# Bilinear gate products: 12 block products of 2 x 256 tokens by Strassen's scheme with 11, in three rounds of four f blocks

**Trace summary.** The page is one execution under the profiler, slowest core; times in us unless marked ns, Lnnn a source line. Parts: engine busy times, 40 slices in busy tenths (PEclk is TensorE's granted clock), DMA queues, the critical chain, the costliest instruction groups (busy, mean ns, idle before and its releaser), DMA issues.

```text
span 577.0 us, 10698 instructions
## 1 busy us (share of the span) xinstructions
PE 537.4 (93%) x3959; PEld 489.3 (85%) x3960; DVE 373.1 (65%) x924; ACT 296.7 (51%) x705; POOL 51.1 (9%) x63
## 2 busy tenths in 40 slices
PE   1659997899999989999999999999999999999996
PEld 0327765699999989999999998888888888999996
DVE  5999999978888897988888876443321221222221
ACT  5656556865555667788777764433232121322322
POOL 1000000002121151000000000530020000200101
PEclk9877898999999989999999999999999999999999
DMA  8999032599322146666776649620010000100000
GB/s 312 286 390 340 17 123 79 177 236 300 83 73 74 33 128 213 244 195 218 257 259 210 228 126 62 160 83 0 1 55 1 0 1 0 57 1 1 28 1 27
DMA packets 46324, 73.31 MB, mean 127 GB/s; under 512 B 16521, under 2 KB 38793, under 8 KB 45385
## 3 DMA queue, kind: packets, MB, share of 16 engines
q1 hardware_dynamic: 44360, 67.97, 38.4%
q0 software_dynamic: 1920, 4.75, 2.6%
HBM read 55.76 MB, written 16.97 MB: 126 GB/s over the span
## 4 chain that ended last, share of the span: by engine, by line
PE 74%; DVE 18%; DMA 4%; ACT 2%; issue 1%; POOL 0%; SPq 0%; DVEq 0%; POOLq 0%; ACTq 0%
PE psum L1394 26%; PE psum L1364 13%; PE psum L1131 11%; PE psum L1188 11%; DVE region L372 4%; PE psum L908 4%; DMA region<-x_rows 3%; PE psum L709 3%; PE psum L859 3%; DVE region L377 3%; PE psum L910 2%; DVE region L425 2%; DVE queries L425 1%; DVE region L336 1%; DVE region L438 1%
## 5 line engine op out<-in xcount | busy, mean ns | idle before, releaser
L1409 DVE TENSOR_TENSOR ga<-ga,psum 128x512 f32<-128x512 f32 (+1 forms) x48 | 26.6, 554 | 124.4 <-PE psum L1394 124.4
L1413 ACT ACTIVATE gh<-ga 128x512 fp32r<-128x512 f32 (+1 forms) x48 | 25.2, 525 | 83.3 <-DVE ga L1409 83.3
L1407 ACT ACTIVATE ga<-psum 128x512 f32<-128x512 f32 (+1 forms) x48 | 23.6, 491 | 73.5 <-PE psum L1394 73.4
L1131 PE MATMUL psum<-xh,w1h 128*128 128x224 f32 x192 | 53.5, 279 | 1.6 <-DVE xl L1014 1.6
L1188 PE MATMUL psum<-hh,w2h 128*128 128x224 f32 x192 | 53.7, 280 | 0.0
L1131 PE MATMUL psum<-xl,w1h 128*128 128x224 f32 x192 | 53.5, 278 | 0.0
L1131 PE MATMUL psum<-xh,w1l 128*128 128x224 f32 x192 | 53.4, 278 | 0.0
L1188 PE MATMUL psum<-hh,w2l 128*128 128x224 f32 x192 | 52.6, 274 | 0.0
L1188 PE MATMUL psum<-hl,w2h 128*128 128x224 f32 x192 | 52.6, 274 | 0.0
L1394 PE MATMUL psum<-yh,wah 128*128 128x512 f32 (+1 forms) x144 | 48.8, 339 | 0.0
L1394 PE MATMUL psum<-yl,wah 128*128 128x512 f32 (+1 forms) x144 | 48.8, 339 | 0.0
(11 more groups left out here) (200 smaller groups left out, 1466.9 us busy)
## 6 DMA issues: line engine op xcount, KB each, us to landing
raw<-w SPq DMA_DIRECT2D x14, 1536.0 KB, 6.6
sorted_x<-region SPq DMA_DIRECT2D x8, 579.0 KB, 14.5
queries<-qk SPq DMA_DIRECT2D x4, 1152.0 KB, 25.0
xrow<-sorted_x SPq DMA_DIRECT2D x7, 579.0 KB, 6.8
region<-x_rows SPq DMA_DIRECT2D x14, 288.0 KB, 3.5
queries<-w SPq DMA_DIRECT2D x2, 1536.0 KB, 15.2
x_rows<-region SPq DMA_DIRECT2D x5, 576.0 KB, 3.5
region<-a SPq DMA_DIRECT2D x2, 1152.0 KB, 9.3
```

The source lines that it names most:

```text
L1131: m = nc.tensor.matmul(bank[HB0 + f % 4][:, 0:cols], wx[:, c, f * P:(f + 1) * P], xx[:, c, 0:cols], start=c == 0 and i == 0, stop=c == KC ...
L1407: m = act.done(ss.activation(x, ba[:, 0:w], ACT.Copy))
L1409: m = dve.done(tt(x, x, bb[:, 0:w], ALU.mult))
L1413: m = act.done(ss.activation(h_, x, ACT.Copy))
```

**Old kernel.**

| what | before |
| --- | --- |
| time, median of 3 runs (lowest to highest) | 578.24 us (578.06 to 579.7) |
| span of the profiled execution | 577.0 us |
| TensorE busy | 537.4 us (93%) |
| VectorE busy | 373.1 us (65%) |
| ScalarE busy | 296.7 us (51%) |
| GpSimd busy | 51.1 us (9%) |
| share of the chain that ended last: gate matmuls (L1394), output matmuls (L1364) | 26%, 13% |

**Computes.**

```python
def _moe2_ref(x, w_a, w_b, w_out):      # x 1536 x 384, w_a and w_b 384 x 1536, w_out 1536 x 384
    a = x @ w_a
    b = x @ w_b
    return (a * b @ w_out).astype(np.float32)
```

**Patch.** Per item, 2 x 2 blocks (halves of 256 tokens against model blocks 0 and 1) are multiplied by a Strassen scheme, and model block 2 is merged into it: 11 block products of 256 tokens, each in three passes, in place of 12. So the weights of an f are nine blocks of 128 columns, five of them sums that GpSimd builds (`weights_sum`), and the tokens of a tile are ten blocks of 256, six of them sums (`columns_sum`); both are split into high and low part after the sums are taken. The expert stage leaves `y` unsplit. The product of an item puts the four results together from four banks: one copy on ScalarE and five operations on VectorE, then the split of the product. The PSUM banks of the gates are used by every item, those of the item before too. Weights are kept for five f at a time; the items go in three rounds (r) of four f, each through all three tiles of 512 tokens, and the output blocks go to SBUF (over `y`) between rounds: copied in the first, added in the second, scaled, added and scattered in the third.

```diff
@@ -95,6 +95,10 @@
     YB = 4
     GF = 2
     TT = 512
+    HT = TT // 2
+    NWC = 9
+    NWS = 5
+    NXC = 10
     ctx = ExitStack()
...
@@ -1058,12 +1061,16 @@
             load1(1)
 
 
-        yh = sb("yh", [P, KC, PADN], F32R, at=ctx)
-        yl = sb("yl", [P, KC, PADN], F32R, at=ctx)
+        y = sb("y", [P, KC, PADN], F32, at=ctx)
         NG = NF2 // GF
         GA = KC * GF * P
         GO = GF * DM
-        extra = sb("raw2", [P, 2 * GA + GO], F32, at=ctx)
+        NTT = N // TT
+        assert KC == 3 and KC * F >= 2 * GA + GO and 2 * HT == TT and KC * P == DM
...
@@ -1228,10 +1233,11 @@
             m_y = []
             for c in range(KC):
                 act.wait(m_p[c])
-                m = act.done(ss.activation(yh[:, c, bass.ds(at_act, CAP)], bank[YB0 + c][:, 0:CAP], ACT.Copy))
-                dve.wait(m)
-                m_y.append(dve.done(tt(yl[:, c, bass.ds(at_dve, CAP)], bank[YB0 + c][:, 0:CAP],
-                                       z32(yh[:, c, bass.ds(at_dve, CAP)]), ALU.subtract)))
+                m_y.append(act.done(ss.activation(y[:, c, bass.ds(at_act, CAP)], bank[YB0 + c][:, 0:CAP], ACT.Copy)))
+                if last and c == 1:
+                    columns_high(0, 1)
+                    columns_sum(0, 0, dve, m_y[1])
+                    columns_high(0, 0)
...
             sp.dma_start(r[:, 2 * GA:2 * GA + GO].rearrange("p (f n) -> p f n", f=GF),
                          wo.rearrange("(f p) n -> p f n", p=P)[:, i * GF:(i + 1) * GF, :]).then_inc(s_g[i % NRING], 16)
 
+        def two(x, at0, at1, n_):
+
+            return bass.AP(tensor=x.tensor, offset=x.offset + at0, ap=[x.ap[0], [at1 - at0, 2], [1, n_]])
+
+        def y_at(t, c, half):
+            return c * PADN + t * TT + half * HT
+
+        def y_pair(t, b0, b1):
+            return two(y[:, 0, 0:1], y_at(t, *b0), y_at(t, *b1), HT)
+
+        def columns_sum(t, k_, q_, *marks):
+
+            in0, in1, op = {0: (((1, 0), (0, 1)), ((0, 0), (1, 1)), ALU.subtract),
+                            3: (((1, 0), (0, 0)), ((1, 1), (0, 1)), ALU.add),
+                            4: (((2, 0), (0, 0)), ((2, 1), (1, 1)), ALU.add)}[k_]
+            i = X_SUM[k_]
+            q_.wait(*marks)
+            if t:
+                q_.wait(m_xl[t - 1, k_])
+            e = {id(dve): vv, id(pool): g}[id(q_)]
+            m_xs[t, k_] = q_.done(e.tensor_tensor(xsum[i][:], y_pair(t, *in0), y_pair(t, *in1), op))
+
+        def columns_from(t, k_):
+            return xsum[X_SUM[k_]][:] if k_ in X_SUM else y_pair(t, *{1: ((0, 0), (1, 1)), 2: ((2, 0), (2, 1))}[k_])
+
+        def columns_high(t, k_, *marks):
+
+            act.wait(*marks)
+            if k_ in X_SUM:
+                act.wait(m_xs[t, k_])
+            m_xh[t, k_] = act.done(ss.activation(xch[t][:, 2 * k_:2 * k_ + 2, :], columns_from(t, k_), ACT.Copy))
+
+        def columns_low(t, k_):
+
+            dve.wait(m_xh[t, k_])
+            at = slice(2 * k_, 2 * k_ + 2)
+            m_xl[t, k_] = dve.done(tt(xcl[t][:, at, :], columns_from(t, k_), z32(xch[t][:, at, :]), ALU.subtract))
+
+        def raw_ab(f):
+            r = ring[f // GF % NRING]
+            return r[:, f % GF * P:f % GF * P + 1], [k_ * GA + c * GF * P for k_ in range(2) for c in range(KC)]
+
+        def weights_sum(f):
+
+            x, (a0, a1, a2, b0, b1, b2) = raw_ab(f)
+            w = wsum[f % 2]
+            if f % GF == 0:
+                g.wait_ge(s_g[f // GF % NRING], 48 * (f // GF // NRING + 1))
+            if f >= 2:
+                pool.wait(m_w[f - 2])
+            pool.done(g.tensor_tensor(w[:, 0:2, :], two(x, b0, a0, P), two(x, b1, a1, P), ALU.add))
+            pool.done(g.tensor_tensor(w[:, 2:4, :], two(x, a1, b0, P), two(x, b1, a0, P), ALU.subtract))
+            m_ws[f] = pool.done(g.tensor_tensor(w[:, 4, :], two(x, a0, a0, P)[:, 0], two(x, b1, b1, P)[:, 0], ALU.add))
+
+        def weights_split(f):
+
+            x, (a0, a1, a2, b0, b1, b2) = raw_ab(f)
+            if f % GF == 0:
+                nc.scalar.wait_ge(s_g[f // GF % NRING], 48 * (f // GF // NRING + 1))
+            if f >= NWS:
+                act.wait(m_free_w[f - NWS])
+            h_, l_ = lazy["wch"][:, f % NWS], lazy["wcl"][:, f % NWS]
+            split(h_[:, 0:2], l_[:, 0:2], two(x, b1, a0, P))
+            split(h_[:, 2:4], l_[:, 2:4], two(x, b2, a2, P))
+            act.wait(m_ws[f])
+            m_w[f] = split(h_[:, 4:NWC], l_[:, 4:NWC], wsum[f % 2][:])
+
+        def split_o(f):
+            r = ring[f // GF % NRING][:, 2 * GA:2 * GA + GO].rearrange("p (f n) -> p f n", f=GF)
+            if f >= NWS:
+                act.wait(m_free_o[f - NWS])
+            m_wo[f] = split(lazy["woh"][:, f % NWS, :], lazy["wol"][:, f % NWS, :], r[:, f % GF, :])
+
+        def prepare(f):
+            weights_split(f)
+            split_o(f)
+            if f % GF == GF - 1 and f // GF + NRING < NG:
+                sp_wait(m_wo[f])
+                load_group(f // GF + NRING)
+
         w1_marks, row_marks = [m_w1], [None]
         m_w2 = hidden(0, m_x0, True)
         sp_wait(m_w2)
...
         def begin_bilinear():
 
             for f in range(GF):
-                split_ab(f)
-
-        load_group(0)
+                weights_sum(f)
+                prepare(f)
+
         trip(E - 2, False)
-        for i in range(1, NRING):
-            load_group(i)
         s_kept = sem("s_kept")
         sp.dma_start(kept_tags, sorted_x[:, 0:CAP, DM:ROW]).then_inc(s_kept, 16)
...
-        for n_ in ("wah", "wal", "wbh", "wbl"):
-            lazy[n_] = sb(n_, [P, NF2, KC, P], F32R, at=bl, side="right")
+        for n_ in ("wch", "wcl"):
+            lazy[n_] = sb(n_, [P, NWS, NWC, P], F32R, at=bl, side="right")
+        for n_ in ("woh", "wol"):
...
         m_y = outputs(E - 1, True)
+        columns_low(0, 1)
+        columns_low(0, 0)
+        columns_sum(0, 4, pool, m_y[KC - 1])
+        columns_high(0, 2)
+        columns_sum(0, 3, dve)
+        columns_low(0, 2)
+        columns_high(0, 3)
+        columns_low(0, 3)
+        columns_high(0, 4)
+        columns_low(0, 4)
         kept, fst = total[:, :, 0], total[:, :, 2]
         dve.wait(m_at)
...
+        for f in range(GF, 2 * GF):
+            weights_sum(f)
+        for k_ in (0, 3, 4):
+            columns_sum(1, k_, pool)
+        pool.wait(m_source)
         g.wait_ge(s_kept, 16)
         for i in range(NT):
...
@@ -1333,103 +1425,161 @@
                                  bounds_check=E * CAP - 1, oob_is_err=False).then_inc(s_tag, 16)
         exp_l.close()
         with bl:
-            for n_ in ("woh", "wol"):
-                lazy[n_] = sb(n_, [P, NF2, DM], F32R, at=bl)
-            wah, wal, wbh, wbl, woh, wol = (lazy[n_] for n_ in ("wah", "wal", "wbh", "wbl", "woh", "wol"))
-            ga = [sb(f"ga{i}", [P, TT], F32, at=bl) for i in range(2)]
+            for t in range(1, NTT):
+                for x, n_ in ((xch, "xch"), (xcl, "xcl")):
+                    x.append(sb(f"{n_}{t}", [P, NXC, HT], F32R, at=bl))
+            wch, wcl, woh, wol = (lazy[n_] for n_ in ("wch", "wcl", "woh", "wol"))
             GB3 = 3
             gh, gl = ([sb(f"{n_}{i}", [P, TT], F32R, at=bl) for i in range(GB3)] for n_ in ("gh", "gl"))
             NS = TT // P
+            FR = 4
+            NR = NF2 // FR
+            assert NF2 % FR == 0 and NWS > FR
             os_ = [raw[0][:, i * DM:(i + 1) * DM] for i in range(NS)]
             s_out = [sem(f"s_out{i}") for i in range(NS)]
             act.wait((pe, pe.n, False))
             dve.wait((pe, pe.n, False))
 
-            TILES = [(i * TT, TT) for i in range(N // TT - 1)] + [(N - TT, TT // 2), (N - TT // 2, TT // 2)]
-            items = [(t, f) for t in range(len(TILES)) for f in range(NF2)]
+            items = [(r, t, f) for r in range(NR) for t in range(NTT) for f in range(r * FR, (r + 1) * FR)]
             LASTI = len(items) - 1
...
+            m_cross, m_right, m_left, m_prod_g, m_g, m_used, m_end, m_gone, m_part = ({} for _ in range(9))
+            A22, A11, A23, A13, A2, A1, A12, A21, AD = range(NWC)
+            BP, BQ, BR, BD = bank[0], bank[1], bank[2], bank[3]
+
+            def product(k, o, pairs):
+
+                r, t, f = items[k]
+                passes = [(w_, i, j, x) for n_, (w_, x) in enumerate(pairs) for i, j in ((0, 0), (1, 0), (0, 1))]
+                for n_, (w_, i, j, x) in enumerate(passes):
+                    if r == 0:
+                        pe.wait((m_xh, m_xl)[j][t, x // 2])
+                    m = nc.tensor.matmul(o, (wch, wcl)[i][:, f % NWS, w_, :], (xch, xcl)[j][t][:, x, :],
+                                         start=n_ == 0, stop=n_ == len(passes) - 1)
                 return m
 
...
+            def gates(k):
+                r, t, f = items[k]
...
+                    pe.wait(m_w[f])
+                if k:
+                    pe.wait(m_right[k - 1])
+                product(k, BP[:, 0:HT], [(A22, 0)])
+                product(k, BP[:, HT:TT], [(A11, 1)])
+                if k:
```

(197 more changed lines are left out.)

**Predicted.** TensorE was taken to set the pace, waiting for nothing before; 12 us saved on its matmuls against about 15 us of stalls behind VectorE's added work gave +3 us: 581 us, range 572 to 590 us.

**Outcome.** The edit cost 4.7% of the run time.

The change made the kernel slower: 604.23 us (median of 4 runs, 603.87 to 606.9) against 578.97 us of the kernel before beside it, a ratio of 1.047 (95% interval 1.044 to 1.050). Nearly all of it, 24.8 us, lies in the bilinear layer: from its first gate matmul to the end of its last output matmul the kernel before takes 227.0 us (345.35 to 572.3 us), the changed one 251.8 us (345.86 to 597.6 us).

A forecast was written before the change was run, and what follows sets the result against it.

The forecast's parts named there:

- 15 us of losses: Bilinear layer: TensorE stalls behind VectorE's splits, the start and the tail without narrow last tiles cost together about 15 us.
- forecast pace of 5.95 us: TensorE, per item of 512 tokens: 3.86 us of gate matmuls and 2.09 us of output matmuls, when it waits for nothing.
- Eleven products save 12 us of TensorE: Gate matmuls: 33 passes of 256 columns take 3.86 us in place of 4.19, 0.33 us less an item, 12 us over 36.
- The splits ahead of the low part make TensorE wait: VectorE queue: splits add about 2.5 us; one such item stalls TensorE 0.4 us, each further in a row about 1.2 us.
- VectorE's operations at the durations of the kernel before: VectorE in the items: 0.69 us per operation of 512 columns, 0.55 us for 384, 0.47 us from one to the next.
- The start at 6 us: Items 0 and 1: splits together with column splits and a late start of the first gates cost 6 us.
- The other side, 572 us: Splits slip into VectorE's idle time, only first items stall: 12 us saved less 6 us; chance of over 0.3% faster 0.30.
- The chance of slower, 0.55: Whole kernel: chance 0.55 that the change makes it slower by over 0.3%, against 0.15 within 0.3%.

**Why the prediction was wrong.**

**The main cause.** The kernel lost 25.3 us because weights and columns are prepared (summed and split) inside the rounds, on a VectorE that the new product already fills for about 4 us of an item's 6, and TensorE waits for it. In the layer the changed kernel took 251.8 us. Two parts of that were taken away one by one. Taking the low part of the product ahead of the splits, which changes the order alone, made it 239.0 us (591.2 us for the whole kernel). Leaving out the sums on GpSimd, which lengthen VectorE's operations, made it 239.6 us. Both together made it 231.5 us (583.8 us), and leaving out all preparation 219.1 us (572.2 us, one run; the kernel before took 577.6 us beside it). Of the last 12.4 us, TensorE's waits make 6.4 (11.3 against 4.9 us), and about 4 come from reading the columns of tile 0 in every item, which ran faster (5.89 against 6.05 us an item). That is no effect of preparation: with everything prepared the 6.05 us stand even in the last items, when all preparation is done. So preparation costs about 29 us in the layer (an estimate, 32.7 less 4), and without it the change would be worth only a few us.

**The losses, added up.** The prediction set 12 us saved on TensorE against 15 us of losses. At the forecast pace of 5.95 us an item the layer would take 214.2 us, 12.8 less than the 227.0 us before; the changed kernel took 251.8 us, so the losses were 37.6 us:

| items (0 to 35) | forecast loss, us | measured loss, us |
| --- | --- | --- |
| 0 to 3 | 6 | 14.5 |
| 4 to 9 | 2 | 5.6 |
| 10 to 12 | 3 | 4.0 |
| 13 to 21 | 0.4 | 4.2 |
| 22 to 25 | 3 | 6.5 |
| 26 to the end | 1 | 2.7 |

**Eleven products save 12 us of TensorE: the mechanism held, the size was too large.** A group of 33 gate matmuls was forecast at 3.86 us from a distance of 0.117 us between matmuls of 256 columns. It took 3.96 us in the items of tiles 1 and 2, and such an item 6.05 us in place of 5.95 us, 2.4 us over 24 of them. With preparation left out the layer was 7.9 us shorter than before, not 12, with 4.9 us of waits in it and with the faster columns of tile 0; without those some 4 us would be left of the 7.9.

**The splits ahead of the low part make TensorE wait: right.** Forecast were 2.5 us between the high and the low part; in item 12 they were 2.5 us (447.17 to 449.66 us). With GpSimd's sums out of the way, moving the low part ahead of them took 8.1 us off the layer, which shows it. The waits that follow were undersized: VectorE's cycle was forecast at 7.1 us in a run of such items and was 7.82 us, TensorE waited 0.65, 2.4 and 1.6 us for the low parts of items 10 to 12, and items 22 to 25, forecast to lose 3 us, lost 6.5 us. In these, 3.1 us are waits at the step from the second to the third round, for a part that VectorE adds and for the operations queued behind it; they stayed when the low part came first.

**VectorE's operations at the durations of the kernel before: this step failed.** The prediction took 0.69 us for 512 columns and 0.55 us for 384. These hold as long as GpSimd is idle. GpSimd's new sums start as soon as the last split has freed their buffer, which is just when the low part runs, and it took 1.2 us there. Operations of 512 columns that read PSUM stayed at 0.68 to 0.69 us beside the sums. Those with both inputs in SBUF were lengthened, and so were small copies and casts; without GpSimd's sums the low part was back at 0.69 us. The Trainium skill, "SBUF — State Buffer", section "Who interferes with whom", has it that a VectorE instruction with two SBUF inputs contends with a GpSimd instruction that reads SBUF, and that one with at most one SBUF input, outside the two-port modes, does not. For the tensor operations these traces agree. By the same section copies, casts and tensor-scalar operations can run in a two-port mode and then contend; the one-input copy of 7 columns took 0.70 us here against 0.16 us, but in which mode it ran no trace shows.

**The start at 6 us: this step was the largest miss.** Items 0 to 3 lost 14.5 us against the pace of TensorE (36.2 against 21.7 us). Nine small operations for the row numbers stand in VectorE's queue ahead of the first product. They took 1.6 us in the kernel before and 5.5 us here under GpSimd's sums, with slowed column sums ahead of them. TensorE stood still for 5.2 us, and then ran the next 8 us at 0.53 and 0.61 of full clock. The prediction had priced neither the contention nor the clock. Without GpSimd's sums, and with the low part first, items 0 to 3 took 26.2 us at full clock.

**The other side, 572 us.** It was that the splits slip into VectorE's idle time. They did not: 14.2 us of waits are for the low part. The kernel reached 572 us only where there was nothing to split, and that it is the same number is chance. The chance of slower, 0.55, was on the right side, but the range ended at 590 us, 14.2 us short. Of what was missing from the sum, contention with GpSimd and the low clock behind its waits measured 12.2 us, and the pace 2.4 us; the undersized waits come on top, so the runs do not say which of these alone put the time outside.

**What to carry to other kernels.**

When a change trades matmuls for vector work, count the vector engine's work per item against the item's matmul time, and then look at what stands in its queue between a result and the engine that waits for it: taking the awaited low part ahead of work for later items was one line, and 13 us (8 us of it order alone). Sums handed to GpSimd are not free for VectorE: durations read while GpSimd was idle do not hold for operations with two SBUF inputs once it runs. A wait of some microseconds can bring a low clock behind it: after 5.2 us it came in both kernels that had such a wait, after about 2 us sometimes. And an experiment that replaces data by other data can change more than it names: here reading one tile's columns for all made the matmuls themselves faster.

**What the runs showed of the hardware that was not expected.**

- A VectorE subtraction of 512 columns with both inputs in SBUF took 1.2 us beside GpSimd's sums and 0.69 us without them; a cast of 12 columns took 1.19 us against 0.17 us. The longest, a sum of 512 columns, took 1.78 us.
- After 5.2 us without a matmul the granted clock was 0.53 and 0.61 over the next 8 us; after a wait of 2.6 us, for item 6's low part, it was 0.68 over 407 to 411 us. After waits of 2.4 and 1.6 us, for the low parts of items 11 and 12, it stayed at 1.00. Yet with the small operations moved, waits of 2.4 and 1.9 us for the same low parts were followed by 0.58 over 457 to 461 us, and without GpSimd's sums a wait of 1.9 us, for item 0's low part, by 0.57 over 376 to 380 us. The length of the last wait alone does not tell.
- The pace of 256-column matmuls was not one number at a granted clock of 1.00. It went with the tile whose columns are read. In the changed kernel item 27 (tile 0) went from 539.32 to 545.21 us and item 30 (tile 1) from 557.33 to 563.38 us, 5.89 against 6.05 us with the same 45 matmuls and no wait:

```profile
539.32 0.28 PE L1456 MATMUL psum<-xch,wch 128*128 128x256 f32 x1
...
545.21 0.28 PE L1456 MATMUL psum<-xch,wch 128*128 128x256 f32 x1
...
557.33 0.28 PE L1456 MATMUL psum<-xch,wch 128*128 128x256 f32 x1
...
563.38 0.28 PE L1456 MATMUL psum<-xch,wch 128*128 128x256 f32 x1
```

Where nothing is prepared every item reads tile 0's columns, and item 7, which stands for tile 1, took 5.89 us:

```profile
388.74 0.28 PE L1446 MATMUL psum<-xch,wch 128*128 128x256 f32 x1
...
394.63 0.28 PE L1446 MATMUL psum<-xch,wch 128*128 128x256 f32 x1
```

From start to start of two gate matmuls that is 0.120 us in tiles 1 and 2 and about 0.115 us where all read tile 0. Every run of the new kernel shows the difference. What it is about tile 0 (its place in SBUF, or something else) stays open.
